# Token softmax and state reads of batch 0 move from the first stage into the first feed-forward block

### What is the reference?

```python
def _attn_ref(x, state):                      # x (8,8,512,64), state (8,8,32,64)
    scores = scale * x @ state.T              # softmax over the 32 states ...
    a = softmax(scores);  xread = a @ state   # ... gives 512 token rows
    scores2 = scale * state @ x.T             # softmax over the 512 tokens ...
    a2 = softmax(scores2); sread = a2 @ x     # ... gives 32 state rows
    return concatenate([xread, sread], axis=2)
# all rows as (4608, 512):
g = relu(x @ w_in) ** 2;  x = g @ w_out       # 512 -> 2048 -> 512
# then a mixture of 8 experts (512 -> 1024 -> 512), the best expert per row, times its gate
```

### What does the change do?

The first stage keeps jobs 0 to 4, 7 to 12 and 15 to 19, in a new order, with the tokens of the second unit loaded by ScalarE's queue into a buffer of their own. The token softmax's maximum, exponential and scaling are issued at the end of the first stage; jobs 5, 6, 13 and 14 of batch 0 go into chunks 1 to 3 of the first feed-forward block. The jobs of batch 1 start in chunk 3 instead of chunk 0 and some chunks take two. Weight chunks are split two ahead instead of four; the first two low splits are GpSimd's, and the weight loads are issued behind the constants. The embeddings are loaded after the first hidden chunk.

```diff
-WARM_AFTER = {8: 2, 10: 2, 3: 2, 11: 2, 12: 10, 13: 2}
-SPLITS_AT = {10: (0,), 3: (1,), 15: (2,), 19: (3,)}
-AHEAD = 4
+FIRST_AT = [[], [(0, 5)], [(0, 6), (0, 13)], [(0, 14), (1, 0)], [(1, 1)], [(1, 2)], [(1, 3)], [(1, 4), (1, 5)], [(1, 6)],
+            [(1, 7), (1, 8)], [(1, 9), (1, 10)], [(1, 11)], [(1, 12), (1, 13)], [], [(1, 14), (1, 15)],
+            [(1, 16), (1, 17)]]
+FIRST_ORDER = (0, 8, 1, 2, 9, 10, 3, 11, 4, 12, 7, 15, 16, 17, 18, 19)
+FIRST_LINES = ((0, 1, 2, 3, 4, 7, 16, 17, 5, 6, 13, 14), (8, 9, 10, 11, 12, 15, 18, 19))
+WARM_FIRST = 8
+WARM_AFTER = {8: 6, 12: 13, 7: 2, 15: 2, 19: 5}
+AHEAD = 2
+EMB_AT = {f: f - 3 for f in range(3, 3 + 8)} | {13: 12}
...
+        def woven(b, a, f):
+            if is_first(b):
+                return FIRST_AT[f]
+            return [(a, k) for k in JOBS_AT[f]] if a is not None else []
...
+            load_state(0, 0)
+            load_x(0, 0)
             sp.dma_start(tau_t[:, :], tau.partition_broadcast(P)).then_inc(ld_c, 16)
+            load_state(1, 0)
+            sp.wait_ge(h_done, 1)
             sp.dma_start(emb[:, :, :].rearrange("p e d -> p (e d)"),
...
-            for k in range(2):
-                load_weights(k)
...
             assert c.n == CONST_FIRST
-            for k in range(2, CHUNKS):
+            for k in range(2):
+                load_weights(k)
+            pool.wait_ge(whi_done, 1)
+            nc.gpsimd.tensor_tensor(win_lo[:, :, 0:2 * P], ..., ALU.subtract).then_inc(wlo_done, 1)
+            load_weights(2)
+            pool.wait_ge(whi_done, 2)
+            nc.gpsimd.tensor_tensor(wout_lo[:, 0:2, :], ..., ALU.subtract).then_inc(wlo_done, 1)
+            for k in range(3, CHUNKS):
                 load_weights(k)
...
         def _(act):
+            act.dma_start(s_raw1[:, :], state_of(0, 1)).then_inc(ld_s1, 16)
+            for t in range(TT):
+                act.dma_start(x_tok1[:, t, :].rearrange("p (h d) -> p h d", h=UH), tokens_of(0, 1, t)
+                              ).then_inc(ld_x1, 16)
...
-            for k in [*first_steps(), *range(UNITS * UJOBS, BJOBS)]:
+            for k in FIRST_ORDER:                      # ScalarE
+                if k == 7:
+                    for g in range(UNITS):
+                        exp_states(0, g * UJOBS + 4)
+                    split_weights(0)
                 job(0, k)
-                for c in SPLITS_AT.get(k, ()):
-                    split_weights(c)
+            split_weights(1)
+            for g in range(UNITS):
+                exp_tokens(0, g * UJOBS + 3)
...
                     split_g(b, f, n)                   # VectorE, in each chunk of a block
                     if not post and f + AHEAD < CHUNKS:
                         split_weights(f + AHEAD)
-                    if a is not None:
-                        for k in JOBS_AT[f]:
-                            job(a, k)
+                    for of, k in woven(b, a, f):
+                        job(of, k)
...
+            for k in FIRST_ORDER:                      # VectorE
+                if k == 7:
+                    for g in range(UNITS):
+                        by_state(0, g * UJOBS + 4)
+                job(0, k)
+            for step, k in ((greatest, 3), (by_token, 4)):
+                for g in range(UNITS):
+                    step(0, g * UJOBS + k)
+            dve.wait_ge(const_ready, CONST_FIRST)
             moe_block(0, 1, S, False)
```

More of the change, by code:

```diff
@@ L53 @@
 EMB_ALL = 2 * NE + 3
+CONST_MASK = 5
 CONST_FIRST = 17
@@ L56 @@
 Y_STORED = [16 * (B + UH), 16 * (B + UH), 16 * B, 16 * B]
+assert len(FIRST_LINES[0]) == BJOBS - UJOBS
 assert TAB % 2 == 0 and UH * NS == P and S == 4 * P and CD == 4 and NT == 34
@@ L115, in bass_attention_two_moe @@
         emb_n = sb("emb_n", [P, 4, NE])
+        side = ExitStack()
+        ctx = side
+        sb("over_win_and_wout_hi", [P, 2 * CD * FF1 + 12 * DM])
+        x_tok1 = sb("x_tok1", [P, TT, UH * D])
+        score1 = sb("score1", [P, TT, P])
+        s_blk_t1 = sb("s_blk_t1", [P, 2, P])
+        s_raw1 = sb("s_raw1", [P, D])
+        mx_1 = sb("mx_1", [P, TT * UH])
+        sm_1 = sb("sm_1", [P, TT * UH])
+        mx2_1 = sb("mx2_1", [P, 1])
+        nb2_1 = sb("nb2_1", [P, 1])
+        sm2_1 = sb("sm2_1", [P, 3])
+        x_head1 = sb("x_head1", [P, 2, S])
+        side.close()
         first = ExitStack()
@@ L126, in bass_attention_two_moe @@
         xt_lo = sb("xt_lo", [P, CD, S], F32R)
[L127 to L139, removed]
         g_hi = sb("g_hi", [P, 2, S], F32R)
@@ L144, in bass_attention_two_moe @@
         x_tok = sb("x_tok", [P, TT, UH * D])
-        x_tok1 = relu_g[:, :, :].rearrange("p a s -> p (a s)").rearrange("p (t d) -> p t d", t=TT)
         x_head = sb("x_head", [P, 2, S])
@@ L277, in bass_attention_two_moe, with is_first, unit @@
                      sm2_1)
-        def beside(a, k):
-            return isinstance(a, int) and a == 0 and UJOBS <= k < 2 * UJOBS
+        def is_first(a):
+            return isinstance(a, int) and a == 0
+        def unit(k):
+            return (k - UNITS * UJOBS) // 2 if k >= UNITS * UJOBS else k // UJOBS
         def lane(a, k):
-            return lane1 if beside(a, k) else lane0
-        def passed(a, k):
-            return 0 if isinstance(a, int) and a == 0 and k < 2 * UJOBS else UJOBS
@@ L288, in jobs @@
-        def jobs(a, k):
-            return k % UJOBS + 1 if beside(a, k) else a * BJOBS + k + 1 - passed(a, k)
-        def x_tok_of(a, g):
[L292 to L303, removed]
+            return lane1 if is_first(a) and unit(k) == 1 else lane0
@@ new lines, in line, with turn, evacs @@
+        def line(a, k):
+            return lane1 if is_first(a) and k in FIRST_LINES[1] else lane0
+        def turn(k):
+            return next(ks for ks in FIRST_LINES if k in ks)
+        def jobs(a, k):
+            return turn(k).index(k) + 1 if is_first(a) else a * BJOBS + k + 1 - UJOBS
+        def evacs(a, k):
+            if is_first(a):
+                ks = turn(k)
+                return sum(j % 2 == k % 2 for j in ks[:ks.index(k) + 1])
+            return a * (BJOBS // 2) + k // 2 + 1 - UJOBS // 2
@@ L305, in yb, with chained, state_of @@
+        def chained(a, k):
+            return 0 if is_first(a) else (a * UNITS + k // UJOBS - 1) * UNIT_SEQ
+        def x_tok_of(a, g):
+            return x_tok1 if is_first(a) and g == 1 else x_tok
+        def woven(b, a, f):
+            if is_first(b):
+                return FIRST_AT[f]
+            return [(a, k) for k in JOBS_AT[f]] if a is not None else []
         def yb(b, f, t, tiles=TT):
             return b * (CF1 * TT) + f * tiles + t + 1
+        def state_of(a, g):
+            return s_v[bass.ds(a, 1), g * P:(g + 1) * P, :].rearrange("a p d -> p (a d)")
@@ L308, in bass_attention_two_moe, with tokens_of @@
+        def tokens_of(a, g, t):
+            return x_v[bass.ds(a, 1), :, t, g * UH:(g + 1) * UH, :].rearrange("a p h d -> p (a h) d")
         block = whole.enter_context(nc.Block())
@@ L312, in _, with load_state, load_x @@
         def _(sp):
-            def load_unit(a, g):
+            def load_state(a, g):
                 u = a * UNITS + g
-                beside_first = isinstance(u, int) and u == 1
-                if not (isinstance(u, int) and u <= 1):
+                if not is_first(a):
                     sp.wait_ge(sbd_ready, u)
[L318 to L324, removed]
-                for t in range(TT):
[L326 to L331, removed]
+                sp.dma_start(s_raw[:, :], state_of(a, g)).then_inc(ld_s, 16)
+            def load_x(a, g):
+                if g:
+                    sp.wait_ge(job_done, jobs(a, 6))
+                elif isinstance(a, int) and a == 1:
+                    sp.wait_ge(job_done, jobs(0, 6))
+                elif not is_first(a):
+                    sp.wait_ge(job_done, jobs(a, UJOBS + 6) - BJOBS)
+                for t in range(TT):
+                    sp.dma_start(x_tok[:, t, :].rearrange("p (h d) -> p h d", h=UH), tokens_of(a, g, t)
+                                 ).then_inc(ld_x, 16)
+            load_state(0, 0)
+            load_x(0, 0)
             sp.dma_start(tau_t[:, :], tau.partition_broadcast(P)).then_inc(ld_c, 16)
+            load_state(1, 0)
+            sp.wait_ge(h_done, 1)
             sp.dma_start(emb[:, :, :].rearrange("p e d -> p (e d)"),
                          expert_emb.rearrange("e d -> (e d)").partition_broadcast(P)).then_inc(ld_emb, 16)
-            load_unit(1, 0)
-            load_unit(1, 1)
+            load_x(1, 0)
+            load_state(1, 1)
+            load_x(1, 1)
             for c in range(CD):
@@ L340, in _ @@
             with sp.Fori(2, B) as a:
-                load_unit(a, 0)
-                load_unit(a, 1)
+                for g in range(UNITS):
+                    load_state(a, g)
+                    load_x(a, g)
             sp.wait_ge(planned, 1)
@@ L411, in _ @@
             assert c.n == CONST_FIRST
-            for k in range(2, CHUNKS):
```

(161 more changed lines are left out.)

### What did one profiled run look like?

How to read it: one execution, slowest core, us unless ns; L and a number is a source line. 1 busy time by engine, 2 the same in 40 slices (tenths; PEclk the granted TensorE clock), 3 DMA queues, 4 the chain that set the end, 5 groups by cost and what they waited for, 6 DMA issues and landing times.

```text
span 1405.0 us, 23689 instructions
## 1 busy us (share of the span) xinstructions
PE 1370.0 (98%) x6885; PEld 1106.1 (79%) x6886; DVE 620.4 (44%) x1313; ACT 539.2 (38%) x860; POOL 206.7 (15%) x322
## 2 busy tenths in 40 slices
PE   7999999999999999999999998799999999999997
PEld 5777787787777877877878887678888878888886
DVE  4544545544544554554453356753222273223521
ACT  3554534435435345345344353132221263223521
POOL 2110000000000000000000001423323263233432
PEclk9999999999999999999999999799999999999999
DMA  5230001001001000000000000542111163212301
GB/s 171 103 91 17 31 17 46 15 1 46 15 1 46 16 15 31 16 15 31 15 0 30 1 31 16 195 158 105 39 43 45 37 253 118 101 45 92 103 33 39
DMA packets 66835, 78.11 MB, mean 56 GB/s; under 512 B 44624, under 2 KB 44656, under 8 KB 66672
## 3 DMA queue, kind: packets, MB, share of 16 engines
q1 hardware_dynamic: 51744, 40.39, 9.2%
q0 software_dynamic: 9984, 28.34, 6.0%
q10 hardware_dynamic: 5072, 8.93, 1.8%
HBM read 59.81 MB, written 18.89 MB: 56 GB/s over the span
## 4 chain that ended last, share of the span: by engine, by line
PE 93%; DVE 3%; ACT 1%; issue 1%; DMA 1%; SPq 0%; POOL 0%; ACTq 0%; DVEq 0%; POOLq 0%
PE PS L599 27%; PE PS L583 26%; PE PS L696 15%; PE PS L722 15%; PE PS L707 2%; PE PS L520 1%; PE PS L678 1%; PE PS L538 1%; PE PS L561 1%; PE PS L544 1%; DVE sel_b L1271 1%; PE PS L568 1%; PE PS L549 0%; PE PS L553 0%; DMA relu_g<-in_x_dram 0%
## 5 line engine op out<-in xcount | busy, mean ns | idle before, releaser
L1076 DVE TENSOR_TENSOR g_lo<-relu_g,g_hi 128x512 fp32r<-128x512 f32 (+1 forms) x144 | 95.4, 663 | 394.7 <-ACT g_hi L831 394.6
L818 ACT ACTIVATE relu_g<-PS 128x512 f32<-128x512 f32 (+1 forms) x144 | 82.7, 574 | 411.7 <-PE PS L583 398.0
L599 PE MATMUL PS<-wout_hi,g_hi 128*128 128x512 f32 x544 | 224.3, 412 | 2.0 <-DVE g_lo L1076 1.9
L583 PE MATMUL PS<-xt_hi,win_hi 128*128 128x512 f32 (+1 forms) x576 | 218.6, 380 | 0.0
L583 PE MATMUL PS<-xt_hi,win_lo 128*128 128x512 f32 (+1 forms) x576 | 218.3, 379 | 0.0
L583 PE MATMUL PS<-xt_lo,win_hi 128*128 128x512 f32 (+1 forms) x576 | 217.9, 378 | 0.0
L599 PE MATMUL PS<-wout_hi,g_lo 128*128 128x512 f32 x544 | 213.0, 392 | 0.0
L599 PE MATMUL PS<-wout_lo,g_hi 128*128 128x512 f32 x544 | 212.1, 390 | 0.0
L1084 DVE CUSTOM_DVE_ANT_0 junk<-y_sb,emb 128x512 bf16<-128x512 f32 x256 | 176.0, 688 | 6.3 <-DVE logit_blk L1084 2.0
L599 PEld LDWEIGHTS PS<-wout_hi,g_hi 128*128 128x128 f32 x544 | 102.2, 188 | 42.5 <-issue 22.0
L696 PE MATMUL PS<-we_hi,xg_hi 128*128 (+1 forms) x312 | 126.8, 407 | 1.8 <-DVE xg_lo L1320 1.4
(11 more groups left out here) (219 smaller groups left out, 1802.8 us busy)
## 6 DMA issues: line engine op xcount, KB each, us to landing
we_raw<-in_moe_w_dram SPq DMA_DIRECT2D x28, 1024.0 KB, 5.4
moe_rows<-y_sb ACTq DMA_DIRECT2D x32, 256.0 KB, 2.2
x_tok<-in_x_dram SPq DMA_DIRECT2D x60, 128.0 KB, 2.5
y_sb<-in_moe_w_in_dram POOLq DMA_DIRECT2D x8, 512.0 KB, 3.8
y_sb<-in_moe_w_out_dram POOLq DMA_DIRECT2D x8, 512.0 KB, 3.8
emb<-in_moe_expert_emb_dram SPq DMA_DIRECT2D x1, 2048.0 KB, 7.9
x_g<-moe_rows,gather_idx POOLq DMA_INDIRECT x42, 3.6
gate_g<-gates,gather_idx POOLq DMA_INDIRECT x40, 2.4
```

The lines of the kernel that those rows point to most:

```text
L583: last = nc.tensor.matmul(PS[:, f % 2, 0:n], w[:, c, f * P:(f + 1) * P], v[:, c, 0:n], start=(m == 0), stop=(m == 3 * CD - 1))
L599: last = nc.tensor.matmul(PS[:, YB + t, :], v[:, f % 2, t * P:(t + 1) * P], w[:, f, :], start=(f == 0 and m == 0), stop=(f == CF1 - 1 and ...
L818: nc.scalar.activation(relu_t[:, 0:n], PS[:, f % 2, 0:n], ACT.Relu).then_inc(relu_done, 1)
L1076: nc.vector.tensor_tensor(g_lo[:, f % 2, 0:n], g_full[:, 0:n], g_hi[:, f % 2, 0:n].bitcast(F32), ALU.subtract).then_inc(glo_done, 1)
```

### How long did it take before?

| what | value |
|---|---|
| median of 3 runs | 1406.59 us |
| the profiled execution, its time and its span | 1406.78 us, 1405.0 us |
| TensorE (PE) matmul busy | 1370.0 us, 98% |
| VectorE (DVE), ScalarE (ACT), GpSimd (POOL) busy | 44%, 38%, 15% |
| chain that ended last | PE 93%, DVE 3%, ACT 1%, DMA 1% |
| granted TensorE clock, 0 to 5, 5 to 10, 10 to 15 us | 1.00, 0.83, 0.50 |
| granted TensorE clock, 30 to 35, 35 to 40, 40 to 45 us | 1.00, 0.66, 1.00 |
| second hidden chunk (12 matmuls), from 39.98 us | 2.78 us |
| GpSimd's low split of a 128x2048 expert weight | 4.65 us |

### What was predicted before the run?

The prediction took TensorE to bound the kernel from its first feed-forward matmul on. Its terms, 15 - 3 - 9.2 - 2, made it about 1 us faster, 1405.5 us, range 1399 to 1411 us.

### What happened to the run time?

Run time went up by 0.82%.

| | before | after |
|---|---|---|
| median | 1406.01 us (4 runs) | 1417.45 us (4 runs, 1416.35 to 1418.4) |
| ratio after / before | | 1.0082, 95% interval 1.0064 to 1.0099 |
| the profiled execution, its time and its span | 1406.78 us, 1405.0 us | 1416.35 us, 1414.6 us |
| first hidden chunk starts | 35.16 us | 24.77 us |
| first hidden chunk ends (its last matmul) | 39.76 us | 27.77 us |

The kernel is slower by 11.4 us, 0.8%. The table places it: the first hidden chunk of the first feed-forward block is done 12.0 us earlier, the block ends 9.4 us later, and all behind it takes as long as before. So the block behind its first hidden chunk has grown by 21.4 us, from 97.5 us (137.23 - 39.76) to 118.9 us (146.63 - 27.77).

A forecast was written before the change was run, and what follows sets the result against it.

The forecast's parts named there:

- an earlier start: Up to the end of the first hidden chunk: earlier tokens and less VectorE and ScalarE work gain some 15 us.
- four jobs moved into the first feed-forward block: First block, where TensorE is full: two transposes of 0.44 us and two state reads of 1.06 us cost 3.0 us.
- two waits of TensorE there: Batch 1, jobs 5 and 13: TensorE waits for VectorE's token scaling some 4.6 us, twice, 9.2 us.
- a late load: First block: the 2 MB embedding load meets the third and fourth weight loads, about 1 us.
- a lowered clock: First block, behind TensorE's waits: lowered clocks may take 1 us.
- the tokens, which landed: First stage: the second unit's tokens, from two queues with weights behind them, land at 7.5 us, 4 us less.
- That the low splits move to GpSimd: Before the first hidden chunk: VectorE sheds three weight splits of 1.23 us.
- The way to the slower side: First block: both waits lower the clock and chunk 3 comes late behind the embeddings, 5 us more, 1410.5 us; slower 0.29.

### Why was the prediction wrong?

The forecast was 1405.5 us, about 1 us faster than before, as the sum 15 - 3 - 9.2 - 2: an earlier start, four jobs moved into the first feed-forward block, two waits of TensorE there, and 1 us each for a late load and for a lowered clock. The range was 1399 to 1411 us. The kernel took 1417.45 us, 11.4 us slower.

The main cause of the slowdown is the pairing of jobs in that block. Job 5 transposes the scaled token softmax (job 13 does it for the second unit). Jobs 4 and 5, and 12 and 13, of batch 1 stand in one chunk each, while job 5 (13) needs a token scaling that VectorE reaches only behind that chunk's other work. With the scaling alone moved one chunk earlier, the changed kernel took 1403.77 us instead of 1417.45, 13.7 us less, which is more than the whole loss. Without these waits the change is a small gain, 2.5 us against the 1406.26 us of the kernel before in the same series.

The prediction had these waits and their length. The step that failed is what it charged behind and beside them: the lowered clock, put at 1 us, measured 4.8 us; a wait for a PSUM bank, put at nothing, took 2.0 us; and the start brought 12.0 us instead of 15. Point by point:

- Two waits of 4.6 us, 9.2 us in all, were forecast, from the way from ScalarE's relu to VectorE's weight split in the trace before: right in mechanism and size. The trace shows 4.66 us at chunk 7 and 9.3 us for both.
- "Lowered clocks after the waits may take 1 us" is the term that failed most in size. In the profiled execution the work behind the waits took 5.2 us longer: outer chunks of 4.35, 4.22 and 3.59 us instead of 2.75, and transposes of 1.09 us instead of 0.44. Some 4.8 us of it is the clock; 0.4 us is the transposes' start from a standstill. The price of the clock was at hand in the trace before (4.53 us for a chunk that takes 2.78 at the full clock) and should have been charged after each long wait. The Trainium skill's page "TensorE: Matmul & The Clock Gate", section "What's actually happening", says that the throttled state is the default and that activity releases it; the trace agrees, with 0.61 and 0.71 of the full clock behind the two waits of 4.7 us.
- One wait was not seen at all: job 0 of batch 1 stands beside job 14 of batch 0 in chunk 3 and uses the same PSUM bank (the buffer that its matmuls write into), which ScalarE empties only behind the chunk's own relu, square, copy and weight split. It cost 2.0 us, and in the profiled execution the clock behind it. The reasoning looked for data that a job needs in the same chunk, and not for the bank. With that job one chunk later the wait was gone from the trace, and the kernel took 1415.87 us, 1.6 us less, a difference no larger than the spread of either kernel's runs.
- The embeddings' collision with a weight load was put at 1 us; the load took 7.9 us and the wait that followed 1.5 us. With the embeddings loaded earlier the load took 3.7 us, the wait was gone and the kernel took 1415.42 us, 2.0 us less, again about the spread of the runs. Right in mechanism, small in size.
- The start: 15 us were forecast and 12.0 us came (39.76 to 27.77 us, the end of the first hidden chunk). Of the 3.0 us missing, 1.5 are a VectorE operation that GpSimd's weight split held up (1.63 us instead of 0.17), and 0.6 the tokens, which landed at 8.14 us and not at 7.5; the rest isn't placed. That the low splits move to GpSimd was counted as time saved on VectorE alone. The 12.0 us are also in part luck: in this execution the clock held at 1.00 through the end of the first stage. In the kernel with the scaling moved, whose first stage is the same, it was 0.70 from 20 to 30 us, and the first hidden chunk started 2.4 us later (27.16 us instead of 24.77).
- The jobs moved into the block cost the 3.0 us that were forecast.

The measured terms add up, from the trace: -12.0 (start) + 3.0 (jobs) + 9.3 + 2.0 + 1.5 (waits) + 5.2 (slower work behind them) = 9.0 us, against 9.6 us between the two profiled spans (1414.6 - 1405.0). The way to the slower side that the forecast named, clock and late load at 5 us more, had these two right, did not have the bank, and was still 7 us short. With all three placements mended (scaling, embeddings, bank) the kernel took 1399.3 us, 7.0 us faster than before: the start's gain was real, and the block gave it away.

### What carries over to other kernels?

Where work is woven into the chunks of a loop that fills TensorE, put two jobs in one chunk only if the second needs nothing, neither data nor a PSUM bank, that another engine does in that chunk; here such a pair cost TensorE 4.7 us, most of the chain through the other engines, and the lowered clock behind it on top. The remedy can be one line: here the input of the late step was ready a chunk earlier, and only its place in VectorE's program made it late. Before work goes to an idle engine such as GpSimd, look at which operations will run on VectorE at that moment.

### What did the runs show of the hardware?

- GpSimd's 2.35 us split of a 128x1024 tile held a 128x16 `tensor_scalar` of VectorE until it ended (1.63 us); with the split started behind the softmax instead of beside it, the same operation took 0.17 us. A `tensor_reduce` of 128x512 that began while the same split ran took 0.68 us, as it did without (0.68 us at 15.38). Size may count too: during GpSimd's second split (2.40 us) three `tensor_scalar` of 128x1 took 0.15 us each, while one of 128x512 that began inside it took 0.62 to 0.84 us and ended 0.28 or 0.29 us after the split in each of the six traces of the changed kernels (it took 0.49 us in the kernel before). That fits a hold, but was not tested: the next such operation, begun after the split, took 0.66 or 0.67 us as well. The Trainium skill's "GPSIMD Engine Reference", section "8. Key points", says that GpSimd shares its SBUF interfaces with VectorE and contends with instructions in a two-port mode or with two SBUF inputs. The trace agrees in that some operations were held and others, during the same split, were not; which mode each ran in, no run here shows.
- The clock behind a wait is not fixed. Behind the 4.7 us waits the next outer chunk was slow in each of the three traces that have them (4.22 and 3.59, 4.32 and 3.60, 4.30 and 3.60 us). Behind the 2.0 us wait for the bank it took 4.35 us in one trace, and 2.76 and 2.77 us in two others with the same wait. Behind a 2.2 us wait in the first stage, which five traces have, the clock fell to the lower level in three and held in two.
- Weight chunk 3's load of 512 KB took 7.9 us when the 2 MB embedding load had been issued 0.9 us ahead of it on another queue; with the embedding load issued some 13 us ahead of it the same load took 3.7 us.
